# A three-stage kernel (decayed attention, MLP, complex token mix): one safety flag from all scans, four chunk places, and casts moved between engines

**Trace summary.** How to read it: one execution, slowest core, us unless ns; L and a number is a source line. 1 busy time by engine, 2 the same in 40 slices (tenths; PEclk the granted TensorE clock), 3 DMA queues, 4 the chain that set the end, 5 groups by cost and what they waited for, 6 DMA issues and landing times.

```text
span 721.1 us, 13261 instructions
## 1 busy us (share of the span) xinstructions
PE 684.0 (95%) x5346; PEld 657.0 (91%) x5346; DVE 429.6 (60%) x700; ACT 298.2 (41%) x470; POOL 212.3 (29%) x267
## 2 busy tenths in 40 slices
PE   4787899989999999999999999998999999999998
PEld 3675889979999989999989999998999999999998
DVE  5986657784566765577753457555563464465324
ACT  5773374632465634454611314343432333333311
POOL 1028936531023550041000000064424442442320
PEclk9998899999999999999999999999999999999999
DMA  7798465653015553024036550231023004004001
GB/s 142 153 220 254 58 85 93 85 74 62 24 19 83 77 85 60 12 41 81 13 52 113 91 97 12 77 121 55 12 73 104 23 33 132 23 12 129 4 0 66
DMA packets 183614, 53.20 MB, mean 74 GB/s; under 512 B 168592, under 2 KB 180368, under 8 KB 183264
## 3 DMA queue, kind: packets, MB, share of 16 engines
q1 hardware_dynamic: 176864, 42.10, 29.4%
q0 software_dynamic: 5824, 9.05, 5.6%
q10 hardware_dynamic: 864, 1.18, 0.5%
HBM read 42.86 MB, written 9.44 MB: 73 GB/s over the span
## 4 chain that ended last, share of the span: by engine, by line
PE 75%; DVE 15%; ACT 6%; issue 3%; DMA 0%; DVEq 0%; ACTq 0%; SPq 0%
PE bank L1252 19%; PE bank L1254 19%; PE bank L1253 19%; PE ring_both L1296 2%; PE ring_both L1431 2%; PE bank L1326 2%; DVE hl L1072 2%; PE ring_both L1252 2%; PE ring_both L1254 2%; PE ring_both L1253 2%; DVE scores L1013 2%; PE bank L1320 1%; DVE qkd L992 1%; PE ring_both L1374 1%; DVE qkd L998 1%
## 5 line engine op out<-in xcount | busy, mean ns | idle before, releaser
L475 POOL DMA_DIRECT2D qk_blk<-in_k_dram x128 | 74.0, 587 | 104.0 <-DVE qkd L992 103.4
L1252 PE MATMUL bank<-uth,w1h 128*128 128x384 f32 x288 | 101.5, 353 | 1.9 <-DVE utl L1060 1.3
L729 POOL TENSOR_TENSOR zf<-xa,sincos 128x384 f32<-128x384 f32 x48 | 47.8, 1017 | 180.3 <-ACT sincos L844 180.3
L1252 PE MATMUL bank<-w2h,hh 128*128 128x384 f32 x288 | 99.8, 346 | 0.0
L1253 PE MATMUL bank<-utl,w1h 128*128 128x384 f32 x288 | 99.3, 345 | 0.0
L1254 PE MATMUL bank<-uth,w1l 128*128 128x384 f32 x288 | 99.1, 344 | 0.0
L1253 PE MATMUL bank<-w2l,hh 128*128 128x384 f32 x288 | 97.1, 337 | 0.0
L1254 PE MATMUL bank<-w2h,hl 128*128 128x384 f32 x288 | 97.1, 337 | 0.0
L1072 DVE SCALAR_TENSOR_TENSOR hl<-bank,hh 128x384 fp32r<-128x384 f32 x96 | 52.8, 551 | 64.7 <-ACT hh L809 63.9
L809 ACT ACTIVATE hh<-bank 128x384 fp32r<-128x384 f32 x96 | 45.8, 488 | 94.9 <-PE bank L1254 94.9
L1252 PEld LDWEIGHTS bank<-uth,w1h 128*128 128x128 f32 x288 | 55.4, 192 | 3.7 <-issue 1.9
(11 more groups left out here) (166 smaller groups left out, 1612.1 us busy)
## 6 DMA issues: line engine op xcount, KB each, us to landing
v_in<-in_v_dram SPq DMA_DIRECT2D x24, 192.0 KB, 3.5
xa<-x_spill SPq DMA_DIRECT2D x24, 192.0 KB, 3.6
xr<-x_spill SPq DMA_DIRECT2D x24, 192.0 KB, 3.5
out_dram<-out_t SPq DMA_DIRECT2D x24, 192.0 KB, 1.9
gate_raw<-in_f_logit_dram SPq DMA_DIRECT2D x3, 1152.0 KB, 8.9
x_spill<-u_tile POOLq DMA_DIRECT2D x18, 192.0 KB, 2.4
w_raw<-in_moe_w_ch_dram SPq DMA_DIRECT2D x3, 768.0 KB, 15.7
f_blk<-in_f_logit_dram SPq DMA_DIRECT2D x72, 32.0 KB, 2.5
```

Source lines behind the costliest of these rows:

```text
L475: queue.dma_start(dst[32 * i:32 * i + 32, p, 8 * half:8 * half + 8, 0:wide], rows.rearrange("(j r) d -> r j d", r=32)).then_inc(loaded[hal ...
L729: ins = pool.tensor_tensor(zf[:, k % 2, i, :], xa[:, k % C, :], sincos[k % 2][:, i, :], ALU.mult)
L1252: pe.matmul(out_ap, wh, xh, start=start, stop=False)
```

**Starting point.**

- time, median of three: 720.68 us
- the profiled execution's own time: 722.86 us
- its span in the profile: 721.1 us
- PE busy: 684.0 us (95%)
- DVE busy: 429.6 us (60%)
- ACT busy: 298.2 us (41%)
- POOL busy: 212.3 us (29%)
- DMA: 53.20 MB, of it 42.86 MB read from HBM
- chain that ended last: PE 75%, DVE 15%, ACT 6%, issue 3%

**Reference program.**

```python
# B, H, S, D = 4, 8, 768, 48;  d_model = H*D = 384;  all float32
f = 1 / (1 + exp(-f_logit))
for t in range(S):                                    # gated linear attention
    state = f[:, :, t, :, None] * state + k[:, :, t, :, None] * v[:, :, t, None, :]
    y[:, :, t] = q[:, :, t] @ state
x = y.transpose(0, 2, 1, 3).reshape(B, S, H * D)

h = (x.transpose(0, 2, 1) @ U @ V).transpose(0, 2, 1) # U 768x32, V 32x768
u = x + h
x2 = u + relu(u @ w_ch1) @ w_ch2                      # w_ch1 384x1536, w_ch2 1536x384

theta = x2 @ w_theta
y2 = w_tok_r @ (x2 * cos(theta)) + w_tok_i @ (x2 * sin(theta))
u2 = x2 + y2
out = u2 + relu(u2 @ w_ch)
```

**Patch.** The flag is now taken from the ends of the scans of all batches (`ends` holds 24 chunks instead of 6), so the separate gate loads, their exponentials, sums and reductions go. The flag is formed when the scans of the last batch are done, and the engines branch on it after the third MLP, ahead of the last; the general path then redoes the leads and MLPs. The first batch's q, k and f have four places instead of two. In that batch the "+1" on the gates moves from VectorE to ScalarE, TensorE's ring of two places is freed by the exponential instead of by that addition, and the first product of the Newton step moves to GpSimd for chunks 1 to 5. The cast `w1h` moves from GpSimd to ScalarE, and the first two `w1l` subtractions stand ahead of `("h", 0)` and `("h", 1)`. The loads of w_ch2 are issued ahead of GpSimd's block memsets. The diff, cut to its core:

```diff
-GATE_EXP = {("A", 4): [1], ("y", 4): [2], ("y", 5): [3]}
-GATE_SUM = {("y", 4): [1], ("A", 5): [2]}
+V_HIGH, V_LOW = ("A", 4), ("A", 5)
+W1_HIGH = [("A", 4), ("y", 4), ("y", 5)]
...
-FIRST_LEAD = [("h", 0), ("w1", 0), ("h", 1), ("sum", 3), ("w1", 1), ("v", 0), ("v", 1), ("most", 0), ("t", 0), ("v", 2),
-              ("w1", 2), ("t", 1), ("t", 2)]
+FIRST_LEAD = [("w1", 0), ("h", 0), ("w1", 1), ("h", 1), ("v", 0), ("v", 1), ("t", 0), ("v", 2), ("w1", 2), ("t", 1),
+              ("t", 2)]
...
+def taken(n):
+    return n + 1 - sum(fill[0] == "f" and at <= n for fill, at in R_FIRST.items())
+def r_taken(a, fill, c=None):
+    return taken(r_done(a, fill, c) - 1)
...
-                q_in = sb("q_in", [P, NXS, H, 64], FP32, raw)
+                q_in = sb("q_in", [P, NL, H, 64], FP32, raw)
...  # SyncE: loads of the first batch (NL = 4), and the branch
             def load_f(c):
-                if c >= 2:
-                    sp.wait_ge(pe_r, r_done(0, "f", c - 2))
+                if c >= NL:
+                    sp.wait_ge(pe_r, r_done(0, "f", c - NL))
...
             load_f(0)
-            for c in range(C - 1):
-                load_f(c + 1)
+            for c in range(C):
+                if c + 1 < C:
+                    load_f(c + 1)
                 load_qkv(c)
-            load_gate(1)
-            load_qkv(C - 1)
-            load_gate(2)
...
-            load_gate(3)
...  # GpSimd
+            for c in range(1, C):
+                pool.wait_ge(act_p, c + 1)
+                if c >= 2:
+                    pool.wait_ge(pe_y, c - 1)
+                pool.tensor_tensor(kd(c), decay(c), keep(c), ALU.mult).then_inc(pool_x, 1)
+                pool.wait_ge(pool_x, c)
+            pool.wait_ge(s_v[(C - 1) % 3], 16 * (C // 3))
+            for n in range(3):
+                ks = slice(n * KF // 3, (n + 1) * KF // 3)
+                pool.dma_start(w2_raw[:, ks, :], w_ch2.rearrange("(k p) n -> p k n", p=P)[:, ks, :]
+                               ).then_inc(s_w2[n], 16)
...
-            for n in range(3):
-                pool.wait_ge(s_w1[n], 16)
-                pool.tensor_copy(w1h[:, n, :], w1_raw[:, n, :]).then_inc(pool_w1h, 1)
...  # ScalarE, kind "f" of the first batch
                     act.activation(decay(c), pairs(ring_r[r_number(0, step) % 2]), ACT.Exp, scale=-1.0
                                    ).then_inc(act_e, 1)
+                    act.wait_ge(act_e, C * a + c + 1)
+                    act.activation(decay(c), decay(c), ACT.Identity, bias=cap[:, 0, P:P + 1]
+                                   ).then_inc(act_one, 1)
...
-                for a in GATE_EXP.get(step, []):
-                    gate_exp_of(a)
+                if step in W1_HIGH:
+                    n = W1_HIGH.index(step)
+                    act.wait_ge(s_w1[n], 16)
+                    act.activation(w1h[:, n, :], w1_raw[:, n, :], ACT.Copy).then_inc(act_w1h, 1)
...  # VectorE, kinds "G" and "N"
-                        dve.wait_ge(act_e, n + 1)
-                        dve.tensor_scalar(decay(c), decay(c), 1.0, None, ALU.add).then_inc(dve_r, 1)
-                        dve.wait_ge(dve_r, r_done(a, "f", c))
+                    dve.wait_ge(act_one, n + 1)
...
-                    dve.wait_ge(act_p, n + 1)
-                    if a == 0:
-                        dve.tensor_copy(ends[:, c, :], gains[:, 3 + c % 2, :, P - 1]).then_inc(dve_ends, 1)
-                    if n >= 2:
-                        dve.wait_ge(pe_y, n - 1)
-                    dve.tensor_tensor(kd(c), decay(c), keep(c), ALU.mult).then_inc(dve_x, 1)
-                    dve.wait_ge(dve_x, n + 1)
+                    dve.wait_ge(dve_g, n + 1)
+                    dve.tensor_copy(ends[:, n, :], gains[:, 3 + c % 2, :, P - 1]).then_inc(dve_ends, 1)
+                    if a == 0 and c > 0:
+                        dve.wait_ge(pool_x, c)
+                    else:
+                        dve.wait_ge(act_p, n + 1)
+                        if n >= 2:
+                            dve.wait_ge(pe_y, n - 1)
+                        dve.tensor_tensor(kd(c), decay(c), keep(c), ALU.mult).then_inc(dve_x, 1)
+                        dve.wait_ge(dve_x, n - C + 2 if later(a) else 1)
...  # VectorE, the flag; called ahead of the last batch's lead
+            def flag():
+                dve.wait_ge(pe_most, 1)
+                dve.tensor_reduce(most_row[:, :], bank_kb[0:1, 0:P], AX.X, ALU.max).then_inc(dve_most, 1)
+                dve.wait_ge(dve_most, 1)
+                dve.tensor_scalar(general[:, :], most_row[:, :], SAFE_DECAY, None, ALU.is_gt).then_inc(dve_flag, 1)
...  # TensorE
-                    if at >= 2:
-                        pe.wait_ge(dve_r, at - 1)
+                    gates = [n for n in range(C) if R_FIRST["f", n] == at - 2]
+                    if gates:
+                        pe.wait_ge(act_e, gates[0] + 1)
+                    elif at >= 2:
+                        pe.wait_ge(dve_r, taken(at - 2))
...
-            pe.wait_ge(dve_flag, 1)
-            g_flag = pe.value_load(general[0:1, 0:1], min_val=0, max_val=1)
+            pe.wait_ge(dve_w1, 3)
+            for b in range(B - 1):
+                for ahead, step in iteration(b):
+                    if step[0] in ATTENTION_KINDS:
+                        attention(b + ahead, step)
+                        if (b + ahead, step) == (B - 1, ATTENTION[-1]):
+                            pe.wait_ge(dve_ends, C * B + 2)
+                            pe.wait_ge(act_kb, NST * B)
+                            pe.transpose(bank_kb[0:1, 0:P], end_most[:, :], ident[:, :]).then_inc(pe_most, 1)
+                    elif step in LEAD + TAIL:
+                        lead(b + ahead, step)
+                    else:
+                        if (b, step) == (B - 2, DN[1][-2]):
+                            pe.wait_ge(dve_flag, 1)
+                            g_flag = pe.value_load(general[0:1, 0:1], min_val=0, max_val=1)
+                        mix_mlp(b, step)
             with pe.If(g_flag > 0):
```

More of the change, by code:

```diff
@@ L30 @@
 NXS = 2
+NL = 4
 HALF = DM // 2
@@ L87 @@
     UP0 += [("up", 0, _f)] + (TAIL_AT[_f] if _f < len(TAIL_AT) else [])
+UP0_ALONE = [("up", 0, _f) for _f in range(KF)]
 DN = [[("dn", _j, _i, _part) for _i in range(TI) for _part in range(3)] for _j in range(2)]
@@ L161 @@
                                      + LEAD + TAIL)}
+AGAIN = {}
+for _b in range(B):
+    for _s in LEAD + (TAIL if _b < B - 1 else []):
+        AGAIN[_b, _s] = len(AGAIN)
 LEAD_HI = {s: n for n, s in enumerate(s for s in LEAD + TAIL if s[0] == "t" or s == ("h", 1))}
@@ L253, in program @@
         cap = sb("cap", [P, NP, P + 1])
-        in_chunk = sb("in_chunk", [RP, RC], BF16)
         in_head = sb("in_head", [P, 2])
-        most = sb("most", [RC, B - 1])
-        most1 = sb("most1", [RC, 1])
-        ends = sb("ends", [P, C, NP])
+        ends = sb("ends", [P, B * C, NP])
         end_most = sb("end_most", [P, 1])
@@ L409, in program @@
         s_const = sem("constants_made")
-        s_f = [sem(f"f_loaded{n}") for n in range(NXS)]
-        s_qk = [sem(f"qk_loaded{n}") for n in range(NXS)]
+        s_f = [sem(f"f_loaded{n}") for n in range(NL)]
+        s_qk = [sem(f"qk_loaded{n}") for n in range(NL)]
         s_fb = [sem(f"f_blocks_loaded{n}") for n in range(NXS)]
@@ L432, in program @@
             "dve_decay", "dve_excess", "dve_keep", "dve_ring_r", "dve_grown", "dve_state", "dve_ring_m"))
-        x_ready = sem("x_ready")
         s_x2 = [sem(f"x2_stored{n}") for n in range(C)]
         s_x2_last = [sem(f"x2_last_stored{n}") for n in range(C)]
-        s_gate = [sem(f"gate_loaded{n}") for n in range(1, B)]
-        act_gate, pe_sum, dve_most, pe_most = (sem(n) for n in (
-            "act_gate_bf16", "pe_decay_sums", "dve_most", "pe_most_transposed"))
+        pool_x = sem("pool_excess")
+        pe_most, dve_most = sem("pe_most_transposed"), sem("dve_most")
         dve_ends, dve_flag = sem("dve_decay_ends"), sem("dve_general_flag")
-        dve_sums = sem("dve_gate_sums")
         g_loaded, g_pads, g_pe_t, g_act_t, g_dve_f = (sem(n) for n in (
@@ L447, in program @@
         g_lead_pe, g_lead_act, g_lead_dve = sem("g_lead_pe"), sem("g_lead_act_hi"), sem("g_lead_dve")
+        g_pe_m, g_act_hi, g_dve_m = sem("g_pe_ring_m"), sem("g_act_hi"), sem("g_dve_ring_m")
+        g_x2 = [sem(f"g_x2_stored{n}") for n in range(C)]
         g_stored, g_out_free, g_fixed = sem("g_stored"), sem("g_out_free"), sem("g_x_replaced")
@@ L552, in _ @@
             load_v(1, 1)
+            for a, c in [(a, c) for a in range(1, B) for c in range(0, C, 2)][1:]:
+                load_f_pair(a, c)
+                load_v(a, c)
+                load_q_pair(a, c)
+                load_v(a, c + 1)
             sp.wait_ge(dve_flag, 1)
@@ L570, in _ @@
                     sp.sem_inc(g_out_free, 1)
[L571 to L575, removed]
+                for n in range(C):
+                    sp.wait_ge(g_x2[n], 16 * (B - 1))
             sp.wait_ge(pe_y, C * B)
```

(155 more changed lines are left out.)

200 lines of the change are left out of this document (80 added, 120 removed).

**Predicted.** TensorE was taken to hold the end from the first MLP's first `up` fill (69.16 us): 2.9 (chunks), 2.5 (last two chunks) and 2.6 us (lead) make 8.0, minus 1.0 leaves 7.0, so 713.7 us, range 709.0 to 718.5.

**Outcome.** Change in run time: -0.50%.

| | before | after |
|---|---|---|
| time, median (lowest to highest), five runs each | 720.61 us (719.91 to 720.88) | 717.60 us (716.16 to 718.70) |
| ratio of the runs, 95% interval | | 0.9950 (0.9931 to 0.9969) |
| the profiled execution's own time, and its span | 722.86 us, 721.1 us | 718.70 us, 716.9 us |
| DMA, of it read from HBM | 53.20 MB, 42.86 MB | 49.71 MB, 39.32 MB |

The kernel is 3.0 us faster by the medians, and 3.6 us by the ratio of the runs. The forecast was 713.7 us: the direction is right and the time lies in the range, but only about half of the 7.0 us came.

What follows compares the result with a forecast made beforehand.

Steps and rivals of the forecast that it cites:

- the `ends` copies: Later batches: 18 copies of 0.16 us on VectorE, mostly under TensorE; with the flag's load and branch, 1.0 us lost.
- the addition's move to ScalarE: First batch's loop: VectorE loses 0.42 us, gates wait for two ScalarE passes of 0.60 us; scan only 0.2 us forward.
- the earlier release of TensorE's ring: First batch's loop: k transposes need only the exponential, next scores come earlier, VectorE loses its 0.51 us wait for the state.
- The product's move to GpSimd: First batch's chunk loop: VectorE loses 0.69 us of work per chunk.
- The start: Start of the first batch's chunks: 0.4 us lost, subtracted from the chunk gains.
- The chunk loop: First batch: 0.7 us gained for each of three chunks and 1.2 us for the slow one; 2.9 us after the start's loss.
- Under the last two chunks: First batch's end: gate exponentials, sums and reductions no longer delay scores and outputs; 2.5 us gained.
- The lead: Last `x_tile` to the first MLP's first fill: gate sums, reductions and flag go, one w1l subtraction moves ahead; 2.6 us gained.
- the w1l subtraction of 1.88 us: Between the last `x_tile` and the first fill: one subtraction moves ahead of that stretch, 1.88 us, part of its 2.6 us.
- The gate reductions: Between the last `x_tile` and the first fill: reductions of 0.55 and 0.20 us go, with the flag's 0.15 us.
- The branch: Flag's load and branch now cut a stream of full TensorE work; 1.0 us lost together with later batches' `ends` copies.
- The clock: Slower case, 722.5 us: w_ch1 lands late and the branch lets TensorE fall to half clock; chance of slower 0.05.

**Why the prediction was right in direction and wrong in size.**

The forecast was a gain of 7.0 us (8.0 ahead of the first MLP, 1.0 given back behind it). The medians gave 3.0 us, 720.61 to 717.60. The two profiled executions are 4.2 us apart. Their head start, the time by which the changed kernel is ahead at the same point of the work, comes about like this:

| stretch | forecast | measured | from |
|---|---|---|---|
| up to the first scores | 0.4 later | 2.2 later | 16.57 to 18.76 us |
| first scores to last `x_tile` copy | 5.8 gained | 4.7 gained | 40.88 to 36.20 us |
| from there to the first matmuls of the MLP (its first fill) | 2.6 gained | 1.2 gained | 11.71 to 10.49 us |
| the first MLP, up to an output of its second half | none | 1.4 gained | head start 3.7 to 5.15 us |
| from there to the end of the third MLP | none | 0.2 lost | head start 5.15 to 4.99 us |
| the new branch | 1.0 lost, with the `ends` copies | 1.0 lost | 67.21 to 68.23 us |

Behind the branch the head start grows again by 0.2 us, to the 4.2 us between the two spans.

**The main cause of the gain** is the first batch's chunk loop, and in it the addition's move to ScalarE together with the earlier release of TensorE's ring, the two PSUM buffers that its transposes and scores take in turn: the two regular chunks went from 7.48 and 7.49 to 6.72 us. The chain of waits shows the loop before and after. Before, it runs from VectorE's addition (L963) into TensorE and stays there until the state is multiplied (2.9 us):

```profile
33.52 0.35 DVE gains L963
33.87 0.04 issue
33.91 0.66 PE ring_both L1282 x4
34.57 0.32 PE bank L1320 x4
...
36.30 0.49 PE bank L1335 x16
36.78 0.02 issue
36.81 0.35 DVE state L1027
```

After, it runs through the f transposes and two ScalarE passes back to VectorE, and TensorE's outputs are off it:

```profile
32.55 0.70 DVE scores L1023
33.25 0.14 issue
33.38 0.64 PE ring_both L1280 x4
34.03 0.02 issue
34.05 0.61 ACT gains L778
34.66 0.02 issue
34.68 0.73 ACT gains L781
```

With the addition alone back on VectorE, and the ring freed by it again, the kernel took 722.25 us and the five chunk periods 37.4 us in all, against 33.0 us. With addition and product both back it took 719.69 us and 36.6 us, its undisturbed chunks 7.48 and 7.49 us. So the flag from all scans, the missing gate loads and the ScalarE cast can't be told from nothing in the time by themselves (ratio to the kernel before 0.9994, interval 0.9974 to 1.0013). Part of what they give is hidden by the clock: the last chunk period was 5.75 us there instead of 6.61, and of the ten runs the five with a mean granted clock of 0.988 to 0.990 have a median of 719.1 us, against 720.9 us for the nine such runs of the kernel before on that chip. With the table load early in both, the ratio is 0.9917 (0.9893 to 0.9941) with the two moves and 0.9994 (0.9974 to 1.0013) without them: that difference is what the loop gives. No run moved the addition without the release of the ring. In the traces the scan comes only 0.17 us earlier behind the scores (3.06 to 2.89 us), the transposes that waited for the release 0.93 us (3.08 to 2.15 us).

**The product's move to GpSimd** was counted as 0.69 us less for VectorE in each chunk. That was worth nothing: with the product alone back on VectorE the chunk period stayed at 6.72 us and the kernel took 718.56 us (717.11 to 721.68), not clearly different from 717.60. The new loop waits for ScalarE (0.73 us ahead of the scan), and the product fits into that wait. Beside a VectorE addition the move does harm: in the kernel with only the addition back, a pair of state products grew from 0.72 to 1.78 us, held until GpSimd's product was done, and the chunks took 8.10 us, against 7.48 with both back.

**The start is the largest missed term: 0.4 us said, 2.2 us measured.** I priced the second ScalarE pass and missed the table load. ScalarE's added wait for the cleared pads stands ahead of the first exponential, and its 1.28 us table load moved behind the waits, from 0.84 to 5.31 us. With that one wait moved behind the exponential, the load was back at 0.83 us, the first scores came 1.10 us and the first fill 1.47 us earlier, and the kernel took 715.34 us. The other 1.1 us of the start are two ScalarE passes of 0.72 us in place of two VectorE additions of 0.43 (I had taken 0.60 for a pass) and transposes of the first exponential's input that end 0.3 to 0.4 us later. The Trainium skill, page "ScalarE: Activation LUTs", section "What ACT_TABLE_LOAD costs", gives 1283 ns for such a load; the trace agrees, with 1.28 us.

**The chunk loop** was forecast at 0.7 us for each of three chunks and 1.2 for the slow one. The periods went from 6.78, 7.48, 7.49 and 9.06 us to 7.07, 6.72, 6.72 and 6.71: the two regular ones gained 0.76 and 0.77 as argued, the first lost 0.29, and the slow one gained 2.35, because no half-clock stretch fell on it. **Under the last two chunks** I took 2.5 us from the gate exponentials and sums; 1.1 us came (6.61 to 5.75 us, and 3.46 to 3.23 us behind it). In the trace before, much of them runs beside VectorE work that has to be done anyway; no run put them back alone.

**The lead**, the stage from the last `x_tile` copy to the first fill, was forecast at 2.6 us (the durations named for it add up to 2.8) and gave 1.2. The step that failed is the w1l subtraction of 1.88 us, counted in full: it had run beside TensorE's and ScalarE's part of the next step (0.86 and 0.49 us), and from the `x_tile` copy to the end of `h` only 0.38 us went (4.73 to 4.35 us). Half of the 1.88 us was itself waiting. In the trace before, the next subtraction of this size takes 0.94 us, and the long one starts beside GpSimd's cast `w1h`:

```profile
57.92 2.88 POOL L676 CAST w1h<-w_raw 128x1536 fp32r<-128x1536 f32 x2
59.72 1.88 DVE L1162 TENSOR_TENSOR w1l<-w_raw,w1h 128x768 fp32r<-128x768 f32 x1
63.10 0.94 DVE L1162 TENSOR_TENSOR w1l<-w_raw,w1h 128x768 fp32r<-128x768 f32 x1
```

The gate reductions (0.90 us) had been counted, the subtraction of 0.94 us that stood beside them ahead of the first `u_tile` had not; without both, 1.20 us went there (1.79 to 0.59 us). Then TensorE was at half clock from about 61 us instead of 65, and from `u_tile` to the fill it took 5.55 us instead of 5.19.

**The branch** was sized right for this profile: 1.0 us had been taken for it and the `ends` copies together. Without the flag's loads, the branches and the general path the stretch around it was 67.20 us, with them 68.23, and 67.21 in the kernel before. The four other kernels with the branch there took 68.21 to 69.14 us, so it can cost up to 1.9.

**The clock** I named only as a danger. In this profile it was a gain: around the first MLP the kernel before ran 13.7 us at half clock and the changed one 10.2, and the head start grew by 1.4 us there. But this gain is luck of the execution as far as the runs show. From the first fill to the same output of the first MLP it took 60.9 to 61.1 us in the three profiles with 13.7 us at half clock, 59.2 to 59.5 in the three with 10.2, and 58.6 in the two with 6.8; and the kernel without the branch, which up to there does the same as the changed one, is among the first three.

With the early table load and no branch together the median was 715.04 us and the lowest of eight runs 713.90 us, near the forecast of 713.7. That is luck and not a confirmation: the branch's 1.0 us, which the forecast had counted, is saved there, while the terms for the last two chunks and the lead stayed too large.

**What to carry to other kernels.**

When work moves off the busiest engine, follow the loop's chain of waits again: by the traces this loop became shorter mainly because a buffer was released one step earlier, which no run tried alone, and work taken from VectorE behind a new wait was worth nothing. Count a removed piece only for what nothing else covered; look in the timeline for what ran beside it. And look at where the first table load lands after any wait is added ahead of the first activation.

**What the runs showed of the hardware.**

- A wait added ahead of the first ScalarE function moved its table load behind it: 0.84 us before, 5.31 us after, 0.83 us with that wait alone moved.
- A VectorE product of two SBUF operands was held until a GpSimd product of two SBUF operands was done: 1.78 us for a pair that takes 0.72. VectorE's scores, one operand in PSUM, ran beside such a product in the changed kernel unchanged at 1.29 us a pair. A subtraction of 0.94 us took 1.88 beside a GpSimd cast.
- The branches in a full TensorE stream, with their loads and skipped bodies, made the stretch around them 68.21 to 69.14 us long in the five kernels that have them there, against 67.20 us in both without, though TensorE's own first gap was 0.46 us. After it VectorE stood still for 3.40 us, "issue" in its row, and its first `hl` of the last MLP came 1.2 us behind the ScalarE one that it needs.
- Half clock fell into the chunk loop (3.4 us of it) in all three kernels with chunk periods of 7.5 us and more, and in none of the five at 6.72 us. Other half-clock stretches of 3.4 us, near 155 and 490 us, came in some profiles and not in others. Runs of one kernel differ by 1.0 to 7.0 us, and the long ones have the lower mean granted clock: with both moves put back, 724.47 us at 0.983 and 717.45 at 0.993; with the early table load and no branch, 719.70 at 0.986 and 713.90 at 0.995. What decides whether such a stretch comes is open.
